# The first layer's first two hidden tiles computed inside the last attention head, with the weight splits and the last division reordered around them

### What does this kernel compute?

```python
def _attn_ref(q, k, v, proj):            # (2, 8, 768, 64) each
    q_bits = (einsum('bhsd,dk->bhsk', q, proj) > 0)          # 6 bits; same for k
    mask = q_bucket[:, :, :, None] == k_bucket[:, :, None, :]
    scores = where(mask, scale * q @ k.T, -1e9)
    attn = exp(scores - max); attn = attn / (attn.sum(-1) + 1e-9)
    return attn @ v

def _moe_ref(x, w_in, w_out):            # x (1536, 512), d_ff 2048
    h = np.maximum(x @ w_in, 0.0)
    return h * h @ w_out

def _moe2_ref(x, w_gate, w1, w2):        # 8 experts of capacity 192, d_ff 1024
    # the pairs (token, expert) are taken by falling logit; a token goes to
    # the first expert that is not full; then per expert
    out[mask] = np.maximum(x[mask] @ w1[e], 0.0) @ w2[e]

x = attention output as (1536 tokens, 512); x = _moe_ref(x); return _moe2_ref(x)
```

### Which lines change?

- PE computes hidden(0) and hidden(1) inside the last head: hidden(0) behind its third `scores_t`, hidden(1) behind its fifth. ACT takes their relu and square (`tile`) inside the last head (tile 0) and right behind its last exponential (tile 1).
- The splits of w_in tiles 0 and 1 and w_out tile 0 move, on ACT and on POOL, from the end of the last pair to the second half of the pair before it, one at a time between other operations.
- The weights are loaded earlier in the attention: w_in in heads 2 to 9, the first four of eight parts of w_out in heads 10 to 13. Only the first of them is waited for by the early splits.
- The finish of the last heads (ACT: `sums(HEADS - 1, 1)` and `high(PAIRS - 1)`; POOL: `low(PAIRS - 1)`; DVE: the turned sums and the reciprocals) stands behind or between the first layer's first tiles. The division of the last half head is inverted by DVE behind the fourth tile, where it was behind the second.
- Buffers r32 and hh, and the semaphores of the tiles, are made with the weight splits; h32 and hl, and xg, xgt, hs, oc, og of the experts, are allocated at other places. The passing of these names is left out of the diff below.

```diff
@@ -220,10 +221,10 @@
             def weights(n):
-                if 4 <= n < 12:
-                    load_in(sp, n - 4)
-                if 9 <= n < 13:
-                    load_out(sp, n - 9)
+                if 2 <= n < 10:
+                    load_in(sp, n - 2)
+                elif 10 <= n < 14:
+                    load_out(sp, n - 10)
...
@@ -355,21 +356,23 @@
                     q_low(pool, p + 2)
+                if p + 2 == PAIRS:
+                    split["in_low"](pool, 0, 0, 0)
                 if p:
                     low(p - 1)
                 low_part(2 * p + 1, 1)
+                if p + 2 == PAIRS:
+                    split["in_low"](pool, 1, 1, 1)
                 low_part(2 * p + 1, 2)
+                if p + 2 == PAIRS:
+                    split["out_low"](pool, 0, 0, 0)
                 low_part(2 * p + 1, 3)
                 low_part(2 * p + 1, 4)
-                if p + 1 == PAIRS:
-                    split["in_low"](pool, 0, 0, 0)
-                    split["in_low"](pool, 1, 1, 1)
-                    split["out_low"](pool, 0, 0, 0)
                 divide(p, 0)
                 divide(p, 1)
                 if p + 1 < PAIRS:
                     v_low_part(2 * p + 2, 0)
-            low(PAIRS - 1)
+            later["low"] = lambda: low(PAIRS - 1)
...
@@ -475,38 +478,43 @@
                 expo(2 * p, 4)
-                if p + 1 == PAIRS:
-                    for taken in (ka_in, kb_in, qa_in, qb_in):
-                        act.wait_ge(taken[0], 32 * (PAIRS - 1) - (16 if taken in (kb_in, qb_in) else 0))
-                        act.wait_ge(taken[1], 32 * (PAIRS - 1))
-                    act.wait_ge(split["w_early"], 16 * 12)
-                    split["in_high"](act, 0, 0)
-                    split["in_high"](act, 1, 1)
-                    split["out_high"](act, 0, 0)
                 v_high(2 * p + 1, 1)
                 expo_high(2 * p, 4)
                 expo(2 * p, 5)
                 high(p - 1)
                 row(2 * p + 1, 1)
                 q_high(p + 2)
+                if p + 2 == PAIRS:
+                    for taken in (ka_in, kb_in, qa_in, qb_in):
+                        act.wait_ge(taken[0], 32 * (PAIRS - 1) - (16 if taken in (kb_in, qb_in) else 0))
+                        act.wait_ge(taken[1], 32 * (PAIRS - 1))
+                    act.wait_ge(split["w_early"], 16 * 9)
+                    split["in_high"](act, 0, 0)
                 v_sum_high(2 * p + 1)
                 expo(2 * p + 1, 0)
                 sums(2 * p, 0)
                 expo(2 * p + 1, 1)
                 expo_high(2 * p + 1, 1)
+                if p + 2 == PAIRS:
+                    split["in_high"](act, 1, 1)
                 expo(2 * p + 1, 2)
                 expo_high(2 * p + 1, 2)
+                if p + 2 == PAIRS:
+                    split["out_high"](act, 0, 0)
                 expo(2 * p + 1, 3)
                 expo_high(2 * p + 1, 3)
                 expo(2 * p + 1, 4)
+                if p + 1 == PAIRS:
+                    split["tile"](act, 0, 0)
                 expo_high(2 * p + 1, 4)
                 expo(2 * p + 1, 5)
                 row(2 * p + 2, 0)
                 v_high(2 * p + 2, 0)
                 v_sum_high(2 * p + 2)
-            sums(HEADS - 1, 1)
-            high(PAIRS - 1)
+            split["tile"](act, 1, 1)
+            later["sums"] = lambda: sums(HEADS - 1, 1)
+            later["high"] = lambda: high(PAIRS - 1)
...
@@ -638,10 +646,12 @@
-            turn(HEADS - 1, 1, 0)
-            turn(HEADS - 1, 1, 1)
-            reciprocals(HIGH)
-            dve.drain()
+            def last_divisors(h):
+                turn(HEADS - 1, 1, h)
+                if h:
+                    reciprocals(HIGH)
+            later["divisors"] = last_divisors
...
@@ -758,6 +768,13 @@
                 last.then_inc(pvf, 1)
+            def early_hidden(g):
+                if g == 0:
+                    pe.wait_ge(mxs, 6 * HEADS - 1)
+                    pe.wait_ge(xl, 5)
+                split["hidden"](pe, g, 0, g)
...
@@ -800,6 +817,8 @@
                 scores_t(2 * p + 1, 1, p, 2)
+                if last:
+                    early_hidden(0)
                 if not last:
...
@@ -813,6 +832,8 @@
                 scores_t(2 * p + 1, 1, p, 4)
+                if last:
+                    early_hidden(1)
                 weigh_low(2 * p + 1, 1, 1)
...
@@ -869,6 +893,26 @@
+    hid, relus, hhs = (sem("first_" + n) for n in ("hid", "relus", "hhs"))
+    r32 = [ctx.enter_context(nc.sbuf_tensor(f"relu{i}", [P, HALF], fp32)) for i in range(2)]
+    hh = [ctx.enter_context(nc.sbuf_tensor(f"h_hi{i}", [P, HALF], f32r)) for i in range(2)]
+    def hidden(pe, g, x0, i):
+        pe.wait_ge(wils, g + 1)
+        n = 0
+        for k in range(DT):
+            xs = bass.ds(x0 + k * S, HALF)
+            for w_, x_ in ((wih[i], xt_hi), (wih[i], xt_lo), (wil[i], xt_hi)):
+                last = pe.matmul(PB[i][:, 0:HALF], w_[:, k, :], x_[:, xs], start=n == 0, stop=n == 3 * DT - 1)
+                n += 1
+        last.then_inc(hid, 1)
+    def tile(act, g, i):
+        act.wait_ge(hid, g + 1)
+        act.activation(r32[i][:], PB[i][:, 0:HALF], ACT.Relu).then_inc(relus, 1)
+        act.wait_ge(relus, g + 1)
+        act.activation(hh[i][:], r32[i][:], ACT.Square).then_inc(hhs, 1)
     def in_view(f):
...
@@ -941,6 +982,8 @@
                 both_low(g, g + 2, g + 1, g % 2)
+                if g == 1:
+                    later["low"]()
...
@@ -996,10 +1039,7 @@
                 act.wait_ge(rows_done, g + 1)
-                act.wait_ge(hid, g + 1)
-                act.activation(r32[i][:], PB[i][:, 0:HALF], ACT.Relu).then_inc(relus, 1)
-                act.wait_ge(relus, g + 1)
-                act.activation(hh[i][:], r32[i][:], ACT.Square).then_inc(hhs, 1)
+                split["tile"](act, g, i)
                 if f_in is not None:
...
@@ -1018,14 +1058,22 @@
-                tile_high(c * FT, 2, 1, 0, None if first else c - 1)
-                tile_high(c * FT + 1, 3, 2, 1)
                 if first:
+                    in_high(2, 2, 0)
+                    out_high(1, 1, 1)
+                    later["sums"]()
+                    in_high(3, 3, 1)
+                    out_high(2, 2, 0)
+                    later["high"]()
                     for g in range(2, 8):
                         tile_high(g, g + 2, g + 1, g % 2)
                         if g == 6:
                             act.wait_ge(divided, 1)
                             act.activation(xt_hi[top, last_pair], rden[top, :], ACT.Copy).then_inc(head_high, 1)
+                else:
+                    tile_high(c * FT, 2, 1, 0, c - 1)
+                    tile_high(c * FT + 1, 3, 2, 1)
                 with act.Fori(4 if first else 1, FT // 2 - 1) as fp:
...
@@ -1061,7 +1109,9 @@
                     if first:
-                        if j == 1:
+                        if j < 2:
+                            later["divisors"](j)
+                        elif j == 3:
...
@@ -1106,22 +1156,14 @@
         def _(pe):
-            pe.wait_ge(split["w_early"], 16 * 12)
-            pe.wait_ge(split["w_ready"], 16 * 5)
+            pe.wait_ge(split["w_early"], 16 * 9)
+            pe.wait_ge(split["w_ready"], 16 * 8)
             pe.sem_inc(rows_done, 2)
             def hidden(g, x0, i):
-                pe.wait_ge(wils, g + 1)
-                if past(g, 2):
-                    pe.wait_ge(relus, g - 1)
-                n = 0
-                for k in range(DT):
-                    xs = bass.ds(x0 + k * S, HALF)
-                    for w_, x_ in ((wih[i], xt_hi), (wih[i], xt_lo), (wil[i], xt_hi)):
-                        last = pe.matmul(PB[i][:, 0:HALF], w_[:, k, :], x_[:, xs], start=n == 0, stop=n == 3 * DT - 1)
-                        n += 1
-                last.then_inc(hid, 1)
+                pe.wait_ge(relus, g - 1)
+                split["hidden"](pe, g, x0, i)
...
@@ -1159,8 +1201,8 @@
                 g0 = c * FT
-                hidden(g0 + 1, x0, 1)
                 if not first:
+                    hidden(g0 + 1, x0, 1)
                     pe.wait_ge(ysbs, c)
...
@@ -1187,13 +1229,13 @@
                 if not last:
-                    pe.wait_ge(head_low, 1)
+                    if not first:
+                        pe.wait_ge(head_low, 1)
                     hidden(g0 + FT, x_next, 0)
                 rows(g0 + FT - 1, 1, False, True)
             batch = DT * S
-            hidden(0, 0, 0)
             chunk(0, 0, HALF, True, False)
...
@@ -1625,7 +1668,7 @@
                 sp.dma_start(wo[:, part * cols:(part + 1) * cols].rearrange("p (k f) -> p k f", k=FT // 8),
-                             w_out[part * rows:(part + 1) * rows, :].rearrange("(k p) f -> p k f", p=P)).then_inc(w_early if part < 4 else w_ready, 16)
+                             w_out[part * rows:(part + 1) * rows, :].rearrange("(k p) f -> p k f", p=P)).then_inc(w_early if part < 1 else w_ready, 16)
```

(25 more changed lines are left out.)

### What does the profiler show before the change?

How to read it: one execution, slowest core, us unless ns; L and a number is a source line. 1 busy time by engine, 2 the same in 40 slices (tenths; PEclk the granted TensorE clock), 3 DMA queues, 4 the chain that set the end, 5 groups by cost and what they waited for, 6 DMA issues and landing times. The chain is left out here.

```text
span 837.2 us, 14217 instructions
## 1 busy us (share of the span) xinstructions
PE 783.4 (94%) x4720; PEld 714.6 (85%) x4720; DVE 379.8 (45%) x875; ACT 377.2 (45%) x655; POOL 398.9 (48%) x326
## 2 busy tenths in 40 slices
PE   5999999999999799999999999984599999999986
PEld 3898898898887688999999999973499999999986
DVE  6576576576672443322232234224555345345500
ACT  2677777777676455545545554530012122212221
POOL 5567777777577576646656675640100110011001
PEclk9999999999999899999999999995599999999999
DMA  6564775875541000100000010010635455364541
GB/s 157 121 150 109 157 180 127 187 187 126 141 126 51 0 1 0 38 1 0 1 38 0 0 39 0 0 38 0 220 122 173 166 176 183 119 218 149 179 170 38
DMA packets 43687, 81.38 MB, mean 97 GB/s; under 512 B 17176, under 2 KB 17176, under 8 KB 43136
## 3 DMA queue, kind: packets, MB, share of 16 engines
q1 hardware_dynamic: 41440, 74.58, 31.5%
q0 software_dynamic: 2048, 6.29, 2.3%
q10 hardware_dynamic: 160, 0.00, 0.0%
HBM read 54.55 MB, written 6.29 MB: 73 GB/s over the span
## 5 line engine op out<-in xcount | busy, mean ns | idle before, releaser
L1122 PE MATMUL banks<-xt_hi,split_parts 128*128 128x384 f32 (+1 forms) x512 | 142.2, 339 | 0.2 <-POOL split_parts L886 0.2
L309 POOL TENSOR_TENSOR pt_lo<-pt,pt_hi 128x768 fp32r<-128x768 f32 x64 | 117.7, 1846 | 48.0 <-ACT pt_hi L438 38.4
L1133 PE MATMUL banks<-split_parts,h_hi 128*128 128x512 f32 x384 | 122.8, 401 | 5.7 <-DVE h_lo L1048 5.6
L886 POOL TENSOR_TENSOR split_parts<-w_in_sb,split_parts 128x512 fp32r<-128x512 f32 x64 | 84.4, 1319 | 91.1 <-ACT split_parts L879 89.8
L1045 DVE TENSOR_TENSOR h<-relu 128x384 f32<-128x384 f32 x64 | 43.6, 681 | 184.6 <-ACT relu L1000 184.6
L431 ACT ACTIVATE pt<-banks 128x768 f32<-128x768 f32 x96 | 78.1, 813 | 60.8 <-PE banks L683 54.2
L544 DVE TENSOR_REDUCE mx<-banks 128x1 f32<-128x768 f32 x96 | 90.5, 957 | 23.4 <-PE banks L710 19.5
L1566 PE MATMUL banks<-x_cols,w_in_sb 128*128 128x192 f32 x512 | 96.6, 342 | 1.1 <-ACT x_cols L1346 1.1
L1122 PEld LDWEIGHTS banks<-xt_hi,split_parts 128*128 128x128 f32 x512 | 94.3, 190 | 3.3 <-POOL split_parts L886 0.5
L1580 PE MATMUL banks<-expert_hidden,w_out_sb 128*128 128x192 f32 x512 | 94.0, 334 | 0.0
L890 POOL TENSOR_TENSOR split_parts<-w_out_sb,split_parts 128x512 fp32r<-128x512 f32 x64 | 84.2, 1315 | 16.2 <-ACT split_parts L882 16.2
(11 more groups left out here) (195 smaller groups left out, 1354.6 us busy)
## 6 DMA issues: line engine op xcount, KB each, us to landing
w_in_sb<-in_moe_w SPq DMA_DIRECT2D x8, 2048.0 KB, 9.7
w_out_sb<-in_moe_w SPq DMA_DIRECT2D x8, 2048.0 KB, 8.6
w_in_sb<-in_moe_w_in SPq DMA_DIRECT2D x8, 512.0 KB, 6.5
w_out_sb<-in_moe_w_out SPq DMA_DIRECT2D x8, 512.0 KB, 6.4
w_out_sb<-in_k SPq DMA_DIRECT2D x16, 192.0 KB, 3.7
w_out_sb<-in_q SPq DMA_DIRECT2D x16, 192.0 KB, 4.0
v_raw<-in_v SPq DMA_DIRECT2D x16, 192.0 KB, 3.4
ka<-split_parts SPq DMA_DIRECT2D x16, 192.0 KB, 3.0
```

The costliest lines, as they stand in the source:

```text
L309: pool.tensor_tensor(pt_lo[x % 2][:], pt[j % 2][:], pt_hi[x % 2][:].bitcast(fp32), ALU.subtract).then_inc(los, 1)
L886: pool.tensor_tensor(wil[i], in_view(f), wih[i].bitcast(fp32), ALU.subtract).then_inc(wils, 1)
L1122: last = pe.matmul(PB[i][:, 0:HALF], w_[:, k, :], x_[:, xs], start=n == 0, stop=n == 3 * DT - 1)
L1133: last = pe.matmul(PB[2 + t][:], h_[:, tc], w_[:], start=start and n == 0, stop=stop and n == 2, skip_group_check=True)
```

### What were the times without the change?

| | before |
|---|---|
| time, median of 3 runs | 836.95 us (836.59 to 838.42) |
| the profiled execution: its own time, its span | 838.97 us, 837.2 us |
| PE busy | 783.4 us (94%) |
| PEld, weight loads | 714.6 us (85%) |
| DVE busy | 379.8 us (45%) |
| ACT busy | 377.2 us (45%) |
| POOL busy | 398.9 us (48%) |
| `in_low`, line 886, POOL, one | 1319 ns (64 of them) |
| `relu`, line 1000, ACT, one | 491 ns |
| granted TensorE clock, mean | 0.966 |

### What did the forecast say?

TensorE was taken as the bound where the change acts, except for one hole. Gains of 8.4 + 0.5 less 1.0 and 0.1 made 7.8 us, giving 829.1 us, 80% range 826.8 to 832.5 us.

### Faster or slower?

New time over old: 0.9899, so faster.

| | before | changed |
|---|---|---|
| time, median | 837.68 us (835.42 to 842.67, 7 runs) | 830.12 us (827.53 to 832.96, 7 runs) |
| ratio, 95% interval | | 0.9899 (0.9868 to 0.9931) |
| again, beside later experiments | 837.82; 837.26 us | 829.08; 826.36 us: 0.9911 (0.9876 to 0.9946); 0.9872 (0.9824 to 0.9921) |
| profiled execution, its time and span | 838.97 us, 837.2 us | 827.54 us, 825.8 us |

The changed kernel is 7.6, 8.7 and 10.9 us faster by the medians of three comparisons. The slices of the page after, 20.6 us each: the fourteenth, which held a 7 for PE and an 8 for the clock before, shows a 9 for both. The lower clock of the first two slices lies in the start of the attention, where the change does nothing.

What follows compares the result with a forecast made beforehand.

Steps and rivals of the forecast that it cites:

- the sum: The whole forecast gain: 8.4 + 0.5 - 1.0 - 0.1 = 7.8 us.
- hole and clock: TensorE's 5.6 us wait ahead of rows(0) and the slow rows(0) and hidden(2) after it: together 8.4 us to gain.
- 2.8 us of it on the clock: After the hole, rows(0) and hidden(2) run at a lowered clock, costing 1.9 plus 0.9 us.
- the early hidden tiles as the cure: Two hidden tiles, 4.2 us, moved before the last head's end; tile 0's low part is then ready, rows(0) follows at once.
- filled waits of the last head: Short TensorE waits in the last head, filled by the early hidden tiles: some 0.5 us gained.
- a wait of about 1 us ahead of hidden(2): After rows(0), in_low(2) comes late behind GpSimd's last two subtractions and the division: about 1 us lost.
- The splits in the second-last pair: Splits between GpSimd's subtractions delay the last two by up to 1.2 us and hold up an exponential: 0.6 us lost.
- 0.5 us given back in the last pair: In the last pair, some 0.5 us regained against the 0.6 us lost in the second-last pair.
- The slower outcome: Serial GpSimd delays stall TensorE in both places, the clock falls again, 8.4 us return plus about 2: 839 us; chance 0.03.

### Why was the prediction right?

The prediction, 829.1 us with a range of 826.8 to 832.5 us, held the measured 830.12 us and its forecast of faster. Its reason held too, in most terms. That the two times agree within 1.0 us is in part luck: three comparisons of the same two kernels gave 7.6, 8.7 and 10.9 us, and in the traces the stretch in question fell by 8.6 us where the sum had 7.8.

**The main cause.** Before, TensorE stood idle for 5.6 us ahead of the first layer's first rows matmuls, waiting for the low part of tile 0, and then ran rows(0) at a granted clock of 0.50 (1.2 GHz instead of 2.4) and hidden(2) at 0.68, a mean over both levels. In the changed kernel neither is there: from the last head's first score matmuls to the start of rows(2) it takes 26.8 us instead of 35.4, with the same TensorE work in it. The prediction priced hole and clock at 8.4 us.

What stood in front of tile 0's relu can be read in the trace before. ScalarE waited 6.7 us with the copy that begins the finish of the last heads (`sums`), for the division on GpSimd, and that stood behind 3.8 us of weight splits. The first row is that wait (total us, times, longest), the others are VectorE's product and subtraction of tile 0 by time (start, us):

```profile
ACT num L448 <- POOL inverse L316: 6.7, 1, 6.7
276.20 1.75 DVE L1045 TENSOR_TENSOR h<-relu 128x384 f32<-128x384 f32 x1 [5.11 <-ACT relu L1000]
278.02 1.46 DVE L1048 TENSOR_TENSOR h_lo<-h,h_hi 128x384 fp32r<-128x384 f32 x1
```

The prediction did not see that these two take 3.3 us there, beside a busy GpSimd, and 0.56 us each where GpSimd is idle: by that estimate about 2 of the 5.6 us of the hole are VectorE's slow work, part of it beside the finish's own subtraction (`low`, 275.73 to 277.53 us).

**The clock was a cost of its own.** The prediction put 2.8 us of it on the clock. With the hole of the kernel before filled by 30 extra matmuls whose result nobody reads, the clock stayed at 1.00 and the stretch was 2.6 us shorter, though nothing else was removed. The size varies: in another profile with the old order, where only buffers lay elsewhere, the clock was back for hidden(2) and the stretch took 34.5 us, so the clock cost 1.8 us there.

**Why the hole is gone: here the prediction said less than the runs.** It named the finish of the last heads in front of tile 0's relu, and gave the early hidden tiles as the cure. The cause was right, the cure not quite. With the two tiles put back behind the last head and all else kept, the stretch is 27.6 us, only 0.8 us longer: hidden(1) covers the relu, square and low part of tile 0. The early tiles are worth just that, about 0.45 us of it filled waits of the last head (0.5 predicted). The order of the finish carries most of the gain. With it put first again in the changed kernel, rows(0) waited 3.1 us and the stretch was 30.9 us. Put behind the first tiles in the kernel before, together with the transpose that inverts the last divisors, and with splits and tiles untouched, it gave 27.9 us and 831.66 us, ratio 0.9922 (0.9893 to 0.9951).

**The parts overlap and depend on each other.** The early splits and loads alone took 4.8 us from the stretch, because the division on GpSimd no longer stood behind 3.8 us of splits; the finish put behind alone took 5.5 us. Their sum exceeds the whole of 8.6 us. The loads were never run apart from the splits. And the finish alone was spoilt by a detail that the prediction did not mention: the inverse transpose on VectorE waits for the last pair's low part. Left behind tile 1 in the changed kernel it waited 3.9 us, held up tile 2, and chunk 0 ended 4.0 us later.

**What comes back.** Predicted was a wait of about 1 us ahead of hidden(2), since GpSimd makes the last subtractions and the division first; it measured 0.5 us, although in_low(2) itself took 1.61 us and not the 1.3 us of the sum. The cause was the one named: with the division moved behind the next splits the wait was gone. The splits in the second-last pair were to cost 0.6 us, with 0.5 us given back in the last pair: an exponential that started 18.3 us behind the pair's `high` before (222.54 to 240.85 us) started 18.7 us behind it after (222.99 to 241.66 us), so 0.4 us, and from there to the last head's first scores 0.5 us came back.

**What the sum left out.** The change also moves buffers. With the placement alone, all instructions as before, a chunk of the first layer took 70.67 us instead of 70.98, about 0.9 us over the last three chunks. The profiled spans differ by 11.4 us: 9.2 us from the last head's row sums to the end of chunk 0, 0.9 us in the other chunks, 2.7 us between them and the routing, less 0.8 us ahead of those row sums and 0.5 us from the routing on. The 0.8 us cannot be told from chance: in the five profiles whose engines run the same instructions up to there, in the old order, the row sums started between 252.8 and 255.1 us. The 2.7 us are not the change's by any run: that stage took 10.3 to 13.0 us over the profiles, 10.3 and 12.0 us in one and the same kernel.

**The slower outcome.** It needed new waits long enough for the clock to fall again. From the second-last pair's second half to the end of chunk 0's first tiles (220 to 325 us) TensorE's longest wait in the changed kernel is 0.6 us, for an exponential, and from the last head to hidden(3) the clock stays at 1.00. The danger was real though: with the finish first again or with the transpose early, waits of 3.1 and 2.5 us came back and, with the slower matmuls behind them, took 4 us. In two partial kernels waits of 1.9 and 2.4 us were each followed by nine matmuls at a granted 0.54, which took 3.75 us instead of 2.1.

Left open: why a kernel with the tiles behind the last head had the lowest ratio of all (0.9868, 0.9833 to 0.9903), though its trace is 0.6 us longer up to the end of chunk 0. The stages behind vary by more than that, and no run separates it from chance.

### What carries over to other kernels?

Where one stage hands over to the next, list what each engine still has queued of the old stage in front of the first operation that the new one waits for; what nothing near needs can stand behind it, and that order was worth more here than starting the new stage's matmuls early (7.5 against 0.8 us). Follow the deferred work to all who wait for it: one transpose left in place gave back 4.0 of the 9.2 us gained up to the end of chunk 0. Price a TensorE hole of some us with the slow stretch behind it, here 5.6 us and 1.8 to 2.8 us, and compare such edits by a stretch of the trace where the whole time varies by several us.

### What did the hardware show that was not expected?

- VectorE and GpSimd slow each other. A subtraction or product of 128x384 elements with two inputs from memory takes VectorE 0.56 us alone and mostly 1.4 to 2.05 us while GpSimd subtracts; GpSimd's 128x512 subtraction goes from 1.29 to 1.60 us. No run was made for this alone; it is read from the overlaps in the traces. The Trainium skill's page "SBUF — State Buffer", section "Who interferes with whom", says that a VectorE instruction with two SBUF inputs contends with a GpSimd instruction that reads SBUF; the trace agrees.
- Where buffers lie in memory changed TensorE's pace: the second chunk, the same matmuls, took 70.67 instead of 70.98 us in all nine profiles with the new placement against the five with the old, and one of its tiles 4.17 instead of 4.18 us on average. Which buffer does it was not tried.
- The clock comes back after different times. In two profiles with the old order, after the same 4.0 us of rows(0) at 0.50, hidden(2) ran at 0.68 in one and at 1.00 in the other.
